# Routing search of a one-core attention and MoE kernel: four untested rounds on a grid of exact values with 3, 4, 5 and 5 digits, the bitwise search behind one branch

**Profiler page.** How to read it: one execution, slowest core, us unless ns; L and a number is a source line. 1 busy time by engine, 2 the same in 40 slices (tenths; PEclk the granted TensorE clock), 3 DMA queues, 4 the chain that set the end, 5 groups by cost and what they waited for, 6 DMA issues and landing times.

```text
span 926.1 us, 15932 instructions
## 1 busy us (share of the span) xinstructions
PE 825.5 (89%) x6038; PEld 795.5 (86%) x6038; DVE 415.3 (45%) x798; ACT 370.6 (40%) x657; POOL 325.3 (35%) x245
## 2 busy tenths in 40 slices
PE   6999999733325899999999999999999999999996
PEld 4898989622314899999999999999999999999995
DVE  6787777477785234234324313423332431432331
ACT  4666666345563133323314323323332332432332
POOL 4777777353001144234127024324412602521001
PEclk8999999866667999999999999999999999999998
DMA  9989999221000121103012112110300211200000
GB/s 180 182 181 198 170 176 179 105 69 68 1 0 10 43 69 69 52 1 137 15 37 68 68 51 68 68 51 2 134 25 25 68 68 51 68 0 26 1 1 25
DMA packets 126805, 65.02 MB, mean 70 GB/s; under 512 B 102448, under 2 KB 119856, under 8 KB 126768
## 3 DMA queue, kind: packets, MB, share of 16 engines
q1 hardware_dynamic: 123696, 55.09, 26.3%
q0 software_dynamic: 3072, 9.44, 3.0%
HBM read 55.07 MB, written 9.44 MB: 70 GB/s over the span
## 4 chain that ended last, share of the span: by engine, by line
PE 85%; DVE 7%; issue 4%; SPq 1%; DMA 1%; ACT 1%; DVEq 0%; POOL 0%; POOLq 0%
PE psum L1371 22%; PE psum L1373 21%; PE psum L1372 21%; DVE junk L1055 4%; PE psum L1151 4%; PE psum L1203 3%; PE psum L1234 3%; PE psum L1249 2%; PE psum L1188 2%; PE psum L1212 1%; PE psum L1302 1%; PE psum L1242 1%; PE psum L1316 1%; PE psum L1180 1%; SPq L438 1%
## 5 line engine op out<-in xcount | busy, mean ns | idle before, releaser
L1133 DVE SCALAR_TENSOR_TENSOR psum<-rg,psum 128x384 f32<-128x384 f32 x128 | 72.0, 563 | 155.1 <-ACT rg L797 155.1
L797 ACT ACTIVATE rg<-psum,three 128x384 f32<-128x384 f32 x128 | 74.5, 582 | 152.8 <-PE psum L1373 152.8
L1371 PE MATMUL psum<-yh,w_high 128*128 128x384 f32 x384 | 130.7, 340 | 0.9
L1371 PE MATMUL psum<-w_high,gh 128*128 128x384 f32 x384 | 128.4, 334 | 0.3 <-DVE gl L1136 0.3
L1373 PE MATMUL psum<-yh,w_low 128*128 128x384 f32 x384 | 128.5, 335 | 0.0
L1372 PE MATMUL psum<-yl,w_high 128*128 128x384 f32 x384 | 128.5, 335 | 0.0
L1373 PE MATMUL psum<-w_high,gl 128*128 128x384 f32 x384 | 128.3, 334 | 0.0
L1372 PE MATMUL psum<-w_low,gh 128*128 128x384 f32 x384 | 128.3, 334 | 0.0
L634 POOL DMA_INDIRECT out_dram<-ys,ids x24 | 24.0, 1001 | 257.1 <-ACT ys L812 252.6
L1123 DVE SCALAR_TENSOR_TENSOR hl<-psum,hh 128x384 fp32r<-128x384 f32 x64 | 35.7, 558 | 165.4 <-ACT hh L787 165.4
L1136 DVE SCALAR_TENSOR_TENSOR gl<-psum,gh 128x384 fp32r<-128x384 f32 x128 | 71.4, 558 | 72.5 <-ACT gh L801 72.5
(11 more groups left out here) (188 smaller groups left out, 1670.1 us busy)
## 6 DMA issues: line engine op xcount, KB each, us to landing
raw<-in_moe_w_dram SPq DMA_DIRECT2D x16, 1536.0 KB, 6.3
f_in<-in_f_logit_dram SPq DMA_DIRECT2D x24, 192.0 KB, 4.1
k_in<-in_k_dram SPq DMA_DIRECT2D x24, 192.0 KB, 4.7
q_in<-in_q_dram SPq DMA_DIRECT2D x24, 192.0 KB, 5.1
v_in<-in_v_dram SPq DMA_DIRECT2D x24, 192.0 KB, 4.3
x_rows<-x_nat SPq DMA_DIRECT2D x24, 192.0 KB, 3.9
raw<-in_moe_w_in_dram SPq DMA_DIRECT2D x12, 256.0 KB, 4.3
raw<-in_moe_w_out_dram SPq DMA_DIRECT2D x12, 256.0 KB, 3.1
```

What stands on the lines that cost most here:

```text
L797: act.activation(rg[:, j % 2, :], banks[j % 3][:, 0:CAP], ACT.Relu, bias=three[:, 0:1]).then_inc(r_done, 1)
L1133: dve.scalar_tensor_tensor(out=bank, in0=rg[:, j % 2, :], scalar=6.0, in1=bank, op0=ALU.min, op1=ALU.mult).then_inc(gg_done, 1)
L1371: pe.matmul(bank, high, rhs_high, start=start, stop=False)
```

**Starting point.**

| | before |
|---|---|
| median of 3 runs | 928.81 us (927.04 to 930.24) |
| profiled execution, its own time | 927.81 us |
| its span | 926.1 us |
| TensorE busy | 825.5 us, 89% of the span |
| VectorE busy | 415.3 us, 45% |
| ScalarE busy | 370.6 us, 40% |
| GpSimd busy | 325.3 us, 35% |
| mean granted TensorE clock | 0.947 |

**Computes.**

```python
def _moe_ref(x, w_gate, w1, w2):
    N, D = x.shape
    E = w_gate.shape[1]
    cap = N // E
    flat = (x @ w_gate).flatten()
    order = np.argsort(-flat)
    assigned = -np.ones(N, dtype=np.int64)
    counts = np.zeros(E, dtype=np.int64)
    for idx in order:
        tok, e = (int(idx) // E, int(idx) % E)
        if assigned[tok] >= 0 or counts[e] >= cap:
            continue
        assigned[tok] = e
        counts[e] += 1
...
    for e in range(E):
        mask = assigned == e
        h = np.maximum(x[mask] @ w1[e], 0.0)
        out[mask] = h @ w2[e]

def _moe2_ref(x, w_in, w_out):
    h = x @ w_in
    relu6 = np.clip(h + 3.0, 0.0, 6.0)
    g = h * relu6 / 6.0
    return g @ w_out
```

**Modification.**

- Four untested rounds search with 3, 4, 5 and 5 digits on a grid: a power of two from the largest logit magnitude (`measure`), times a step that shrinks to 1/16 with each digit. Keys are found by a multiply and an add in place of bit operations. The table of key movements is in PSUM (`move_ps`), and the untested rounds write their choice to PSUM.
- The threshold is spread by one matmul from `base`; the product `thead` is gone.
- The bitwise search of 8 digits stays behind one branch, with its loop inside. Values for a further round are made only there.
- Set-up of the tables moves into the last attention units on VectorE. The warming matmuls ahead of the first round go, and the others have new counts.
- GpSimd's split of the first expert's weights waits for the turned values of rounds 0, 1 and 2 at three places.
- Of the 24 tiles of `in_column` VectorE makes 14 (2 singly, 12 in two broadcast operations) where it made 17 singly, and ScalarE 10 in two halves where it made 7.
- The first expert's first products wait for each third of `xl` in place of all.

```diff
+HOT_FIRST = 2
 HOT_GROUP = 6
-HOT_DVE = 17
+HOT_DVE = 14
+HOT_ACT = 5
 PLACE = 6
 UNCHOSEN = 4096.0
-COARSE = 3
-COARSE_STEPS = 6
-SKIPPED = (STEPS - COARSE_STEPS) * COARSE
+DIGITS = (3, 4, 5, 5)
+COARSE = len(DIGITS)
+BEFORE = tuple(sum(DIGITS[:r]) for r in range(COARSE + 1))
+COARSE_STEPS = BEFORE[COARSE]
+MOST = max(DIGITS)
...
+        move_ps = psum[:, ND:ND + 2 * MOST - 1]
         low_ps, order_ps = p6[:, P:P + NT * NE], p6[:, P + NT * NE:P + 2 * NT * NE]
...
+        def exact_rounds(eng, over, body):
+            with eng.If_ne(over, 0):
+                with eng.Fori(COARSE, COARSE + ROUNDS) as r:
+                    with eng.If_ne(over, 0):
+                        body(r)
...
+                    if q == 0 and i == 0:
+                        pool.wait_ge(v_turned, 1)
+                    if q == 0 and i == 4:
+                        pool.wait_ge(v_turned, 2)
+                    if q == 1 and i == 0:
+                        pool.wait_ge(v_turned, 3)
...
             pool.wait_ge(x_rows_ready, 1)
-            pool.wait_ge(chosen, 1)
             expert_split(0)
-            pool.wait_ge(placed, 1)
+            pool.wait_ge(settled, 1)
...
+            load_flag(act, over)
+            exact_rounds(act, over, search)
+            act.wait_ge(placing, PLACE)
+            act.sem_inc(settled, 1)
             act.mul(parts[:, :, 0, :], in_block[:, :, :], lane[:, 0:1]).then_inc(parts_done, 1)
             away = junk_a[:, 0:P * (NT - HOT_DVE)]
-            for n in range(HOT_DVE, NT):
-                done = act.activation(away[:, P * (n - HOT_DVE):P * (n - HOT_DVE) + P], columns[:, :], ACT.Abs, scale=-1.0,
-                                      bias=column_of[:, n:n + 1])
-            done.then_inc(distance_done, 1)
-            act.wait_ge(distance_done, 1)
-            act.activation(in_column[:, HOT_DVE:NT, :].rearrange("p n c -> p (n c)"), away, ACT.Relu, scale=-1.0,
-                           bias=ones[:, 0:1]).then_inc(columns_done_too, 1)
+            for half in range(2):
+                begin = HOT_DVE + HOT_ACT * half
+                for n in range(begin, begin + HOT_ACT):
+                    done = act.activation(away[:, P * (n - HOT_DVE):P * (n - HOT_DVE) + P], columns[:, :], ACT.Abs, scale=-1.0,
+                                          bias=column_of[:, n:n + 1])
+                done.then_inc(distance_done, 1)
+                act.wait_ge(distance_done, half + 1)
+                act.activation(in_column[:, begin:begin + HOT_ACT, :].rearrange("p n c -> p (n c)"),
+                               away[:, P * HOT_ACT * half:P * HOT_ACT * (half + 1)], ACT.Relu, scale=-1.0,
+                               bias=ones[:, 0:1]).then_inc(columns_done_too, 1)
...
+                step(dve.tensor_scalar(unit_lane[:, :], unit_step[:, :], digit_f[:, 0:1], None, ALU.mult))
+                dve.tensor_tensor(unit_move[:, 0:MOST - 1], unit_lane[:, 1:MOST], unit_lane[:, 0:MOST - 1], ALU.subtract)
+                dve.tensor_scalar(unit_key[:, :], unit_lane[:, 0:1], -2.0, None, ALU.add)
+                step(dve.tensor_scalar(unit_move[:, MOST - 1:2 * MOST - 1], unit_lane[:, :], -1.0, None, ALU.mult))
...
+                if not more_state(tt):
+                    if b == 0:
+                        set_up_digits()
+                    if b == 1:
+                        set_up_weights()
+                    if b == 2:
+                        set_up_keys()
...
+                if start_of(r) < COARSE:
+                    dve.tensor_tensor(low_ps.rearrange("p (n e) -> p n e", e=NE), logit[:, :, :], wide24(mx_ps),
+                                      ALU.not_equal).then_inc(passed_over, 1)
+                    dve.wait_ge(passed_over, r + 1)
+                else:
+                    dve.tensor_tensor(chn[:, :, :], logit[:, :, :], wide24(mx_ps), ALU.not_equal).then_inc(chosen, 1)
+                    dve.wait_ge(chosen, r - COARSE + 1)
+
+            def make_values(r):
+
+                left = low_ps if start_of(r) < COARSE else flat(chn[:, :, :])
+                dve.scalar_tensor_tensor(out=flat(vm[:, :, :]), in0=left, scalar=-BIG, in1=flat(logit[:, :, :]),
                                          op0=ALU.mult, op1=ALU.add).then_inc(v_made, 1)
                 dve.wait_ge(v_made, r + 1)
                 for tiles in (slice(0, PART // 2), slice(PART // 2, PART)):
                     wide, narrow = widening(tiles)
                     dve.tensor_copy(wide, narrow).then_inc(v_wide_first, 1)
+
+            def measure():
+
+                dve.tensor_reduce(peak[:, :], flat(logit[:, :, :]), AX.X, ALU.max, apply_absolute_value=True).then_inc(measured, 1)
+                dve.wait_ge(peak_turned, 1)
+                dve.tensor_reduce(peak_all[:, :], peak_ps, AX.X, ALU.max).then_inc(measured, 1)
+                dve.wait_ge(measured, 2)
+                dve.tensor_scalar(octave[:, :], peak_all[:, :].bitcast(I32), 0x7F800000, None, ALU.bitwise_and).then_inc(measured, 1)
+                dve.wait_ge(scale_spread, 1)
+                dve.tensor_scalar(scale[:, :], scale_ps, SMALLEST, None, ALU.max).then_inc(scaled, 1)
+                dve.wait_ge(scaled, 1)
+                dve.tensor_scalar(coarse_first[:, :], unit_key[:, :], scale[:, 0:1], None, ALU.mult).then_inc(scaled, 1)
+                dve.tensor_scalar(step_size[:, :], unit_step[:, :], scale[:, 0:1], None, ALU.mult).then_inc(scaled, 1)
+                dve.wait_ge(scaled, 3)
...
+            def test(key, m):
+                dve.tensor_scalar(junk[:, :], v_dve, key, count_from[:, 0:1], ALU.is_ge, ALU.add,
+                                  accum_out=count_d[:, :]).then_inc(count_done, 1)
+                if isinstance(m, int) and m == 0:
+                    dve.tensor_scalar(move_ps, unit_move[:, :], scale[:, 0:1], None, ALU.mult).then_inc(scaled, 1)
+                    dve.wait_ge(scaled, 4)
+                dve.wait_ge(count_done, m + 1)
+                dve.wait_ge(counted, m + 1)
+                dve.scalar_tensor_tensor(out=ok[:, :], in0=count_a, scalar=0.5, in1=count_d[:, :],
+                                         op0=ALU.mult, op1=ALU.is_le).then_inc(ok_ready, 1)
...
+                    test(key[:, 0:1], m)
+                    last = i == DIGITS[r] - 1
+                    at = MOST - 1 + i if last else i
+                    dve.tensor_tensor(coarse_pre[:, :], key[:, :], move_ps[:, at:at + 1], ALU.add).then_inc(pre_done, 1)
+                    dve.wait_ge(pre_done, m + 1)
+                    dve.wait_ge(n_ready, m + 1)
+                    out = base[:, :].bitcast(F32) if last else coarse_key[:, :]
+                    dve.scalar_tensor_tensor(out=out, in0=digit_ps, scalar=step_size[:, i:i + 1], in1=coarse_pre[:, :],
+                                             op0=ALU.mult, op1=ALU.add).then_inc(base_done if last else bits_ready, 1)
...
-                dve.wait_ge(base_done, r + 1)
-                dve.tensor_scalar(thead[:, :], head[:, :], base[:, :].bitcast(F32), None, ALU.mult).then_inc(t_known, 1)
...
+                coarse(r)
                 limit_choice(r)
                 choose(r + 1)
-
-            choose(0)
-            for r in range(COARSE):
-                search(r, COARSE_STEPS, 0)
+            judge(COARSE)
...
+            for n in range(HOT_FIRST):
                 done = dve.tensor_scalar(in_column[:, n, :], columns[:, :], column_of[:, n:n + 1], None, ALU.is_equal)
-                if n % HOT_GROUP == HOT_GROUP - 1 or n == HOT_DVE - 1:
-                    done.then_inc(columns_done, 1)
+            done.then_inc(columns_done, 1)
+            for begin in range(HOT_FIRST, HOT_DVE, HOT_GROUP):
+                dve.tensor_tensor(in_column[:, begin:begin + HOT_GROUP, :], columns[:, :].unsqueeze(1).broadcast_to([P, HOT_GROUP, P]),
+                                  column_of[:, begin:begin + HOT_GROUP].unsqueeze(2).broadcast_to([P, HOT_GROUP, P]),
+                                  ALU.is_equal).then_inc(columns_done, 1)
...
+                    if isinstance(r, int) and r == 0:
+                        if n == PART - 1:
+                            pe.wait_ge(measured, 1)
+                            pe.matmul(peak_ps, peak[:, 0:1], ident[:, :], start=True, stop=True).then_inc(peak_turned, 1)
+                        if n == 3 * PART - 1:
+                            pe.wait_ge(measured, 3)
+                            pe.matmul(scale_ps, ones[0:1, :], octave[:, :].bitcast(F32), start=True, stop=True).then_inc(scale_spread, 1)
...
+            def threshold(r):
+                pe.wait_ge(base_done, r + 1)
+                pe.matmul(thr_ps, base[:, 0:1].bitcast(F32).broadcast_to([P, P]), head[:, :], start=True, stop=True).then_inc(t_ready, 1)
+
+            pe.wait_ge(x_copied, NT)
+            for r in range(COARSE):
                 turn_values(r)
-                pe.wait_ge(flag_ready, r - COARSE + 1)
-                pe.sem_inc(passed, 1)
-                load_flag(pe, over)
-
```

(105 more changed lines are left out.)

187 lines of the change are left out of this document (94 added, 93 removed).

**Outcome.** The edit saved 3.4% of the run time.

The changed kernel takes 896.77 us, median of 4 executions (895.84 to 898.44), where the kernel before took 928.66 us (927.04 to 930.24). The ratio is 0.9659, 95% interval 0.9636 to 0.9681: 31.9 us or 3.4% less. The profiled execution of the changed kernel has a span of 895.6 us, that of the kernel before 926.1 us, so the two traces compared here differ by 30.5 us. TensorE's mean granted clock is 0.954 (0.947 before).

What follows compares the result with a forecast made beforehand. The prediction took the routing's serial chain, about 178 to 306 us, with the search ending last, as the bound. Gains of 22.7, 2.8, 3.0, 2.0, 0.5, 3.7, 1.0, less 0.9, sum to 34.8 us: 894 us, 887 to 902.

Steps and rivals of the forecast that it cites:

- Nine digits at 2.52 us, the sign conversion and the separate threshold product: Routing's threshold search: 17 digits, 9 fewer, save 22.7 us; sign conversion and threshold product dropped in four rounds save 2.8.
- Start without the 5.0 us of warming matmuls, less 2 us for slower transposes and for spreading the scale: Ahead of the first values: 5.00 us of warming matmuls go, 2 us given back, 3.0 us gained.
- GpSimd's split of the weights kept off VectorE's widening copies between rounds: Between search rounds: GpSimd's splitting no longer meets the widening copies (mean 493 ns, one pair 2.0 us), 2.0 us gained.
- Judging the choice earlier, without a fifth set of values: Behind the search: judging starts without the fifth set of values, 0.5 us gained.
- Branch in place of seven loop tests, and in_column shared anew: Around in_column: seven VectorE loop tests (5.0 us issue) become one branch, in_column's 3.8 us reshared, ScalarE last; 3.7 us gained.
- First expert's products earlier: Experts' start: the first expert starts two of three xl (0.55 us each) earlier, 1.0 us gained.
- The experts' matmuls behind it are untouched: Behind the routing: the experts' matmuls were taken as unchanged, with no term in the sum.
- Set-up moved into the attention: Last attention units: moved set-up, and GpSimd against the small key operations, cost perhaps 0.9 us.
- The other side: After four rounds: coarser grid leaves one expert over capacity; exact round (20 us) plus values, judging, tests (17 us): 931 us.

Runs made afterwards that it cites:

- a kernel with the new number: Changed kernel with in_column shared 18 to 6 (VectorE 18 tiles, ScalarE two halves of 3) in place of 14 and two halves of 5: 898.19 us, ratio 0.9682.
- the one with all changes and 15 digits: Changed kernel with digits 3, 4, 5, 3, in_column 18 to 6, gap and first-expert warming changed, scale multiplied into the digit-summing matrix: 890.82 us, ratio 0.9585.

**Why the prediction was right.**

The forecast was 894 us in a range from 887 to 902, as the sum of eight terms, 34.8 us; 896.8 us was measured, 31.9 us less than before. The main cause is what it named: nine digits of the threshold search, each a count pass and three small steps, fewer on one serial chain. VectorE makes 17 count passes in place of 26, and the four searches together fell from 70.0 to 44.1 us, 25.9 of the 30.5 us by which the two profiled spans differ. With three digits added to the changed kernel the searches took 7.8 us more and the kernel 909.6 us; with the tested round turned untested in the kernel before, which also takes two digits off, it took 924.6 us beside 928.0, so leaving out the test is worth little.

Term by term, what was forecast in brackets and then what the pair of traces shows:

- **Nine digits at 2.52 us, the sign conversion and the separate threshold product (predicted 25.5):** 25.9. Two errors cancel, which is luck. A digit costs 2.59 us now, because the next key takes 219 ns in place of 160: its factor is a per-partition column and no longer a constant; with a constant a digit took 2.52 again. Against this the first search no longer meets GpSimd on its small operations (17.4 us for six digits before, where the third search took 15.9; a step of 0.15 us took 1.12 there).
- **Start without the 5.0 us of warming matmuls, less 2 us for slower transposes and for spreading the scale (3.0):** 1.2. This step was mis-sized: 3.8 us came back, and not 2. With the warmers put back the first count came 2.8 us later, so their removal is worth 2.8 net of slower transposes, and 1.6 us of this go to measuring the scale.
- **GpSimd's split of the weights kept off VectorE's widening copies between rounds (2.0):** only 0.4. The mechanism is right: with the split let run, the first two stretches between rounds (from the threshold's matmul to the next first count) grew from 7.0 and 6.9 to 9.0 and 9.3 us. And in the first stretch the product that makes the values and the copies behind it take 2.2 us less in the changed kernel than in the kernel before. But the sum left out that the transposes behind the copies now run at a lower clock: the first stretch as a whole became shorter by 1.0 us only, and the second, which had met no GpSimd before, went from 6.0 us with 24 transposes at a mean granted clock of 0.95 to 6.9 us with 0.74. Why the clock is lower stays open: with the old number of warming matmuls put back the stretches took 1.4 us less, but so they did in a kernel with the new number.
- **Judging the choice earlier, without a fifth set of values (0.5):** 0.3.
- **Branch in place of seven loop tests, and in_column shared anew (3.7):** 3.55. ScalarE ends `in_column` last, as said. With the loop run without the outer branch the stage took 2.6 us more, so the branch is most of it. With 18 tiles on VectorE and 6 on ScalarE, where the change has 14 and 10, it took 1.4 us less.
- **First expert's products earlier (1.0):** 0.7 at their start, given back by 0.9 in the products behind it, since TensorE began them at half the clock: 0.52 us for one of 384 columns in place of 0.33. "The experts' matmuls behind it are untouched" failed in this trace. Three of eight further traces with the same warming at this place began at full speed, so the 0.9 us is a matter of the execution; that seven more warming matmuls about the gathered tiles take it away (three traces of three) is likely and not shown.
- **Set-up moved into the attention (-0.9 with GpSimd's contention):** -0.7 in the pair of traces, but this is luck: the first choice came at 178.0 to 184.2 us in the twelve traces with the set-up moved, and at 178.3 and 178.7 in the two without. TensorE stood idle for 2.0 us in each of the twelve (last section).

The other side, an exact round behind a grid too coarse, was priced at 37 us and is real: with 3, 3, 4, 4 digits the round ran and the kernel took 925.7 us, where 889 would have been due without it.

So the large errors lie on one side: 1.6 us between the rounds and 0.9 us at the experts' start are TensorE's clock, in part or wholly at 0.5 (1.2 GHz), where the sum took it at 1.0 (2.4 GHz) and had charged it only at the start, and 1.8 us are the start itself, where it had charged too little.

The Trainium skill, "SBUF — State Buffer", section "SBUF: two separate sides", says that VectorE and GpSimd take turns with a shared pair of ports for a whole instruction, and that this holds for VectorE's operations in a two-port mode, and for those with two SBUF inputs beside a GpSimd operation that reads SBUF. The traces agree: the product that makes the next values took 0.36 us with one input in PSUM and GpSimd busy around it, and 1.17 with both in SBUF.

**What to carry to other kernels.**

In a chain of small steps that hand over between engines, count the steps and multiply by the start-to-start time of one: that term held within 2% here, two small errors cancelling. Charge TensorE's clock in every stretch behind such a chain, and where it matters keep TensorE busy without a break up to the first large work; warmers that ended early gave nothing here (22 lasted 1.5 us of a gap of 2.8, and the transposes behind them ran at 0.63). Work that is "moved to where the engine is idle" must also be looked at beside the neighbour on the shared ports and beside the engine that waits for its result.

**What the runs showed beyond this.**

**Small operations beside a busy GpSimd, an idle TensorE behind them, and a clock that may fall.** The set-up of the key tables was moved from behind the attention, where GpSimd is nearly idle, into its last units. Timeline of the kernel before:

```profile
174.31 0.25 DVE L932 TENSOR_SCALAR group<-group,weight 128x128 bf16<-128x128 bf16 x1
...
174.85 0.17 DVE L935 TENSOR_SCALAR first_key<-offs 128x2 int32<-128x2 int32 x1
```

The same operations in the changed kernel, with GpSimd busy at the decay (the first) and at splitting weights (the second), and TensorE behind them:

```profile
165.05 1.32 DVE L948 TENSOR_SCALAR group<-group,weight 128x128 bf16<-128x128 bf16 x1
...
166.66 1.16 DVE L951 TENSOR_SCALAR first_key<-offs 128x2 int32<-128x2 int32 x1
167.73 1.27 DVE L971 TENSOR_TENSOR a_sb<-psum,causal 128x512 f32<-128x512 f32 x2
...
169.11 1.08 PE L1366 MATMUL psum<-a_sb,v_in 128*48 128x128 f32 x16 [2.00 <-issue]
```

An operation on two columns took 1.16 us in place of 0.17. TensorE stood idle for 2.0 us before this line in all twelve traces of kernels with the moved set-up, and in neither of the two that have it behind the attention. In six of the twelve the clock fell to 0.5 in or behind this idle stretch. The changed kernel and the one with all changes and 15 digits, 168 to 174 us (same columns as above):

```profile
168.00:170.00 2.00, 0.89 (x16) 0.86 (x16) 1.97 (x8) 0.00 (x0) 1.02 (x1) 1.00 0.00 0
170.00:172.00 2.00, 2.00 (x28) 1.76 (x24) 1.42 (x9) 0.68 (x2) 0.00 (x0) 1.00 0.00 0
172.00:174.00 2.00, 2.00 (x30) 1.81 (x32) 1.14 (x8) 0.90 (x2) 1.02 (x1) 1.00 0.27 98
```

```profile
168.00:170.00 2.00, 0.03 (x2) 0.06 (x3) 2.00 (x4) 0.00 (x0) 1.88 (x2) 0.80 0.04 15
170.00:172.00 2.00, 2.00 (x18) 1.64 (x18) 1.63 (x11) 0.04 (x1) 0.00 (x0) 0.50 0.00 0
172.00:174.00 2.00, 2.00 (x17) 1.78 (x18) 0.00 (x0) 0.54 (x1) 0.00 (x0) 0.50 0.00 0
```

The first choice came at 178.98 us in the one and at 184.21 in the other. That two kernels with the same code in this stretch part so is why small differences between the medians above were not read as effects. A kernel with the set-up moved back behind the attention was not run, so that the moved set-up causes the 2 us and the scatter is read from traces and not shown by an experiment.

**A loop that runs no body is not free.** Seven tests of a flag cost VectorE 5.6 us of issue where one branch cost 1.1, 0.65 us a test by the difference. The Trainium skill, "Advanced Engine Details and Errata", section "Control Flow Timing", gives about 108 ns for a compare-and-branch. Seven of these would be 0.8 us, an estimate from that figure; the trace shows 4.5 us more with the seven tests, so a test costs more than its one compare. What the rest is spent on no run here shows.
